# Input transposes, sign products and output copies in another order in an attention and MoE kernel

## The edit

TensorE: in a step the sign products of the next pair and the weighing of V come ahead of the transposes of the next pair's Q and K. ScalarE: the casts of turned Q and K move from the steps `u` 0 and 1 to 1 and 2, ahead of that step's cast of the probabilities; both copies of an output half are made together, ahead of that cast and of the exponential. VectorE: the subtractions for Q and K move from 0 and 1 to 1 and 2, ahead of that for the probabilities; `make_bits` is called at the end of step 4 in place of the beginning of step 5. The slots and semaphores are as before.

```diff
--- before.py
+++ after.py
@@ -554,17 +554,17 @@
                 scores(g)
                 if g >= LAG:
                     turn_probs(g - LAG)
+                if u == 3 and i < NP - 1:
+                    signs(i + 1, False)
+                if u == 4 and i < NP - 1:
+                    signs(i + 1, True)
+                j, part = divmod(g - 8, HT)
+                if j >= 0:
+                    weigh(j, part)
                 if u == 0 and i < NP - 1:
                     turn("Q", i + 1)
                 if u == 1 and i < NP - 1:
                     turn("K", i + 1)
-                j, part = divmod(g - 8, HT)
-                if j >= 0:
-                    weigh(j, part)
-                if u == 3 and i < NP - 1:
-                    signs(i + 1, False)
-                if u == 4 and i < NP - 1:
-                    signs(i + 1, True)
             turn_probs(STEPS - 5)
             weigh(2 * NH - 3, 1)
             turn_probs(STEPS - 4)
@@ -684,9 +684,6 @@
                 lo = D * (j // 2 % 2)
                 act.wait_ge(o_ready, j + 1)
                 act.copy(x_half(j), o_bank(j)[D - lo:2 * D - lo, :])
-
-            def copy_other(j):
-                lo = D * (j // 2 % 2)
                 if j:
                     act.wait_ge(o_done, j)
                 act.copy(o_part[lo:lo + D, :], o_bank(j)[lo:lo + D, :]).then_inc(o_copied, 1)
@@ -706,17 +703,15 @@
             high_turned("K", 0)
             for g in range(STEPS):
                 i, u = g // U, g % U
+                if u == 1 and i < NP - 1:
+                    high_turned("Q", i + 1)
+                if u == 2 and i < NP - 1:
+                    high_turned("K", i + 1)
                 if g % HT == 2 and g >= 11:
                     copy_half((g - 11) // HT)
                 if g >= LAG:
                     high_probs(g - LAG)
-                if u == 0 and i < NP - 1:
-                    high_turned("Q", i + 1)
-                if u == 1 and i < NP - 1:
-                    high_turned("K", i + 1)
                 exponential(g)
-                if g % HT == 2 and g >= 11:
-                    copy_other((g - 11) // HT)
                 if i in (1, 2) and 4 <= u < 7:
                     high_w(i - 1, (u - 4,), 3)
                 if i == NP - 1 and u in (1, 2):
@@ -728,18 +723,15 @@
             high_probs(STEPS - 5)
             high_probs(STEPS - 4)
             copy_half(2 * NH - 3)
-            copy_other(2 * NH - 3)
             high_probs(STEPS - 3)
             high_probs(STEPS - 2)
             high_probs(STEPS - 1)
             copy_half(2 * NH - 2)
-            copy_other(2 * NH - 2)
 
             act.wait_ge(scores_ready, STEPS)
             for f in range(EARLY, EARLY + 2):
                 high_w(f)
             copy_half(2 * NH - 1)
-            copy_other(2 * NH - 1)
 
             def high_x(g, n, used, done, which=(0, 1)):
 
@@ -909,17 +901,17 @@
             make_bits(0)
             for g in range(STEPS):
                 i, u = g // U, g % U
-                if u == 5 and i < NP - 1:
-                    make_bits(i + 1)
                 evacuate(g)
                 if g % HT == 0 and g:
                     reciprocals(g // HT - 1)
+                if u == 1 and i < NP - 1:
+                    low_turned("Q", i + 1)
+                if u == 2 and i < NP - 1:
+                    low_turned("K", i + 1)
                 if g >= LAG:
                     low_probs(g - LAG)
-                if u == 0 and i < NP - 1:
-                    low_turned("Q", i + 1)
-                if u == 1 and i < NP - 1:
-                    low_turned("K", i + 1)
+                if u == 4 and i < NP - 1:
+                    make_bits(i + 1)
             reciprocals(2 * NH - 1)
             low_probs(STEPS - 5)
             low_probs(STEPS - 4)
```

## The computation

```python
q_bits = (np.einsum('bhsd,dk->bhsk', q, proj) > 0)
k_bits = (np.einsum('bhsd,dk->bhsk', k, proj) > 0)
mask = q_bucket[:, :, :, None] == k_bucket[:, :, None, :]
scores = np.where(mask, scale * np.matmul(q, k.transpose(0, 1, 3, 2)), -1e9)
attn = np.exp(scores - np.max(scores, axis=-1, keepdims=True))
attn = attn / (np.sum(attn, axis=-1, keepdims=True) + 1e-09)
x = np.matmul(attn, v)                       # then [1536, 512]
x = (1.0 / (1.0 + np.exp(-(x @ w_gate))) * (x @ w_val)) @ w_out
h = x @ w_in                                 # [1536, 2048]
out = np.where(h >= 1, h, np.where(h <= -1, 0.0, (h + 1) ** 2 / 4)) @ w_out2
```

## Where the time went without the edit

| | |
|---|---|
| time, median of 3 runs | 839.4 us (837.92 to 844.09) |
| profiled execution, its own time | 839.4 us |
| profiled execution, span | 837.6 us |
| PE (TensorE matmuls) busy | 803.4 us, 96% |
| ACT (ScalarE) busy | 395.8 us, 47% |
| DVE (VectorE) busy | 374.6 us, 45% |
| POOL (GpSimd) busy | 239.9 us, 29% |
| granted TensorE clock, mean | 0.992 |

### One profiled run, no edit

One profiled execution on the slowest core, in us unless ns is written; L12 is line 12 of the kernel. 1 busy time (PEld: TensorE's weight loads), 2 busy tenths in 40 slices (PEclk: granted clock), 3 DMA queues, 4 the chain that ended last, 5 costly groups with the idle time before them and its releaser, 6 DMA issues.

```text
span 837.6 us, 10601 instructions
## 1 busy us (share of the span) xinstructions
PE 803.4 (96%) x3984; PEld 689.4 (82%) x3984; DVE 374.6 (45%) x615; ACT 395.8 (47%) x642; POOL 239.9 (29%) x242
## 2 busy tenths in 40 slices
PE   3699999999998999999999999999999999999998
PEld 2589989999987878888888888888888888888886
DVE  2387888888875231131111311115433443344333
ACT  1289898899896533221111223324433443344332
POOL 0256786576668564100000014441200000000000
PEclk9799999999999999999999999999999999999999
DMA  4987636754520242100000002321000100010001
GB/s 98 227 160 159 141 74 142 155 108 92 136 80 1 74 140 90 50 1 1 1 0 1 1 26 76 126 85 41 1 1 1 50 1 1 1 50 1 1 1 50
DMA packets 62978, 51.15 MB, mean 61 GB/s; under 512 B 29008, under 2 KB 52304, under 8 KB 62800
## 3 DMA queue, kind: packets, MB, share of 16 engines
q1 hardware_dynamic: 62928, 50.48, 24.6%
HBM read 27.27 MB, written 3.15 MB: 36 GB/s over the span
## 4 chain that ended last, share of the span: by engine, by line
PE 81%; POOL 4%; SPq 4%; ACT 3%; DVE 3%; issue 2%; DMA 1%; POOLq 0%; ACTq 0%
PE ps L524 16%; PE ps L526 16%; PE ps L525 16%; PE ps L637 5%; PE ps L639 5%; PE ps L638 5%; PE ps L504 5%; PE ps L517 3%; PE ps L518 3%; PE ps L492 2%; PE ps L495 2%; SPq L265 2%; POOL arena L407 1%; POOL probs L399 1%; PE ps L464 1%
## 5 line engine op out<-in xcount | busy, mean ns | idle before, releaser
L524 PE MATMUL ps<-xh,arena 128*128 128x512 f32 x480 | 187.0, 390 | 0.0
L526 PE MATMUL ps<-xh,arena 128*128 128x512 f32 x480 | 186.9, 389 | 0.0
L525 PE MATMUL ps<-xl,arena 128*128 128x512 f32 x480 | 186.8, 389 | 0.0
L407 POOL TENSOR_TENSOR arena<-stage,arena 128x1024 fp32r<-128x1024 f32 (+2 forms) x32 | 81.4, 2552 | 243.8 <-ACT arena L701 243.6
L935 DVE TENSOR_TENSOR gate<-ps,gate 128x512 f32<-128x512 f32 x36 | 24.9, 692 | 205.0 <-ACT gate L757 205.0
L897 DVE TENSOR_TENSOR body<-ps,body 128x768 fp32r<-128x768 f32 x96 | 91.7, 956 | 35.8 <-ACT body L675 34.6
L524 PEld LDWEIGHTS ps<-xh,arena 128*128 128x128 f32 x480 | 90.1, 188 | 18.8 <-issue 0.2
L526 PEld LDWEIGHTS ps<-xh,arena 128*128 128x128 f32 x480 | 90.1, 188 | 18.7
L525 PEld LDWEIGHTS ps<-xl,arena 128*128 128x128 f32 x480 | 90.1, 188 | 18.6
L757 ACT ACTIVATE gate<-ps 128x512 f32<-128x512 f32 x36 | 21.5, 598 | 173.4 <-PE ps L526 172.9
L886 DVE TENSOR_SCALAR_CACHE_REDUCE probs<-ps 128x768 f32<-128x768 f32 x96 | 91.2, 950 | 13.7 <-PE ps L495 13.1
(11 more groups left out here) (81 smaller groups left out, 1170.1 us busy)
## 6 DMA issues: line engine op xcount, KB each, us to landing
stage<-in_moe_w_out_dram SPq DMA_DIRECT2D x28, 256.0 KB, 3.3
body<-qh SPq DMA_DIRECT2D x32, 192.0 KB
body<-kh SPq DMA_DIRECT2D x32, 192.0 KB
stage<-in_moe_w_in_dram SPq DMA_DIRECT2D x16, 256.0 KB, 2.8
qn<-in_q_dram SPq DMA_DIRECT2D x16, 192.0 KB, 4.3
kn<-in_k_dram SPq DMA_DIRECT2D x16, 192.0 KB, 5.5
body<-ql SPq DMA_DIRECT2D x16, 192.0 KB
body<-kl SPq DMA_DIRECT2D x16, 192.0 KB
```

What stands on the lines that cost most here:

```text
L524: pe.matmul(dst, wh, ah, start=start, stop=False)
L525: pe.matmul(dst, wh, al, start=False, stop=False)
L526: return pe.matmul(dst, wl, ah, start=False, stop=stop)
```

## Measured

The kernel now needs 1.1% more time.

The changed kernel takes 849.73 us, median of 7 runs (848.2 to 853.98), beside 842.24 us for the kernel before in 7 runs (837.92 to 844.09). The ratio is 1.0108, 95% interval 1.0085 to 1.0133: slower by about 9.1 us (0.0108 x 842.24). The two medians alone lie 7.5 us apart, a ratio of 1.0089, which is inside that interval; the means of the same runs are 850.4 and 841.3 us, 9.2 us apart. The kernel before stood at 839.4 us in its first three runs, on which the prediction was built.

A forecast was written before the change was run, and what follows sets the result against it. The prediction took TensorE as the limiting engine, with only 5.0 us of waits from 60 to 270 us to give back. It summed 839.4 - 1.5 + 1.0 = 838.9 us, range 834.5 to 843.5 us.

The forecast's parts named there:

- the 1 us put on: Attention stage: added time for some of the 32 output copies losing about 0.1 us and K's later split holding score matmuls.
- some of the L492 waits may go: Score matmuls, 3.6 us of waits from 60 to 270 us: some may vanish with the later Q and K splits; unsized.
- K's slot: PSUM slot of the turned K: its later split may hold a score matmul once a pair; no separate size.
- The 1.5 us taken off: Attention stage: time saved by filling the Q transposes' wait at each pair's start, perhaps also some score matmul waits.
- The gain it forecast: Start of each pair: weighing matmuls placed ahead fill the Q transposes' slot wait, longest 0.3 us, sum 0.7 us.
- the delay of 0.47 us: ScalarE's second output copy ahead of the probabilities' cast: takes 0.47 us, pushes the subtraction's end from 141.84 to about 142.3.
- The 0.1 us of room: Between the delayed subtraction's end, about 142.3, and the score matmul at 142.43: about 0.1 us left, absorbing most delay.
- The strongest way to slower: Where casts are already late, 32 second copies each stop TensorE most of 0.47 us: up to 15 us, near 850 us; over 1% slower 0.08.

## Looking back

### Why the prediction was wrong

- **The main cause.** The attention stage goes through the heads in pairs, twelve steps to a pair; three PSUM slots are taken in turn, and each is free again when VectorE has subtracted the rounded part of what lies in it or evacuated it. The change moves the ScalarE casts and VectorE subtractions of the turned Q and K from steps 0 and 1 to steps 1 and 2. Q then waits on ScalarE behind an exponential and on VectorE behind the evacuation of the next scores, and the transposes of K, which need the slot freed by it, start 0.42 us late; the scores of step 3 wait 0.57 us in the same way for K. The steps 1 and 2 of a pair took 3.59 and 2.88 us in place of 2.85 and 2.08. With these casts and subtractions put back alone the kernel took 843.5 us, 1.003 times the one before, against 1.0108: 6.6 of the 9.1 us. Moved alone, they cost 1.0154.
- **What failed.** The step of the sum that failed is the 1 us put on. The prediction took the later split first as a possible gain ("some of the L492 waits may go, since the split of the Q and K slots now comes in a later step"; L492 is the first line of the score matmuls) and then put 1 us on for the delayed copies and for K's slot together, and nothing for Q's. A later split frees a slot later, and no run shows a wait that it took from the score matmuls. The term was mis-sized: with TensorE's new order and the merged copies in place, the moved casts cost 1.16 us a pair (30.38 against 29.22), about 7 us over six pairs, where 1 us in all was allowed. The 1.5 us taken off did not come either: no kernel of these runs was faster than the one before.
- **How it could have been read.** In the trace of before:

```profile
150.22 0.95 DVE L866 SCALAR_TENSOR_TENSOR ql<-ps,qh 128x768 fp32r<-128x768 f32 x1
...
151.08 0.95 DVE L886 TENSOR_SCALAR_CACHE_REDUCE probs<-ps 128x768 f32<-128x768 f32 x1
...
151.31 0.85 PE L464 MATMUL ps<-ident,kn 128*128 128x128 f32 x6
```

The low part of Q starts at 150.22 and the K transposes at 151.31, 0.14 us after that subtraction's end (150.22 + 0.95). In the changed kernel about the same 0.15 us lie between the subtraction (159.52 + 0.95) and the transposes that wait for it (160.62), so there was nothing to spare before. The evacuation of the next scores started at 151.08, behind it. An evacuation takes 0.95 us on VectorE: to put it ahead of Q's subtraction had to push that past the K transposes by most of a microsecond or more. With the casts and subtractions moved alone, the K transposes waited 1.4 us; in the changed kernel the weighing matmuls, 0.7 us of ready work, now come ahead of them and fill a part. The prediction looked at the slot of the probabilities and not at this one.
- **The gain it forecast is there, and is small.** The Q transposes no longer wait for their slot: step 0 went from 3.16 to 2.77 us. But the transposes put behind the weighing of V, alone, made the kernel 1.0028 times as long, because what is gained in step 0 (0.52 us) is given back in steps 1 to 3. The later transposes make ScalarE's work later: in step 3 the second output copy started 1.84 us after the step's first score matmul in place of 1.28, and the sign products, which want its bank, waited for it. What lengthened steps 1 and 2 was not taken apart.
- **The copies.** Forecast was that the delay of 0.47 us is mostly absorbed. It was: the merge alone cost 0.25 us a steady pair, not 0.47 us at each of the 32 copies, though at 1.0043 it is not nothing. The 0.1 us of room that the prediction read between the subtraction and the score matmul was none: in the trace of before 0.14 us also pass between a subtraction's end and the work that waits for it (148.33 to 148.47). The strongest way to slower in the prediction was that the copies stop TensorE for most of 0.47 us each, which would end near 850 us. It named about the right time by the wrong cause, which is luck: put apart again in the changed kernel, the copies gave back 1.6 us (1.0108 - 1.0089).
- **Not forecast at all.** The sign products, put ahead of the weighing, run into their wait for the output copy. TensorE's new order alone costs 1.0066; step 3 was 4.27 us. In the changed kernel this wait is gone, and so it is when only the merged copies or only the moved casts stand beside the new order (1.0030 and 1.0089). So the parts do not add up: each of the three alone is slower (1.0154, 1.0066, 1.0043), all three together are 1.0108, and what one part costs depends on the others. The moved casts cost 1.54% alone, 0.78% beside the new order and the merged copies, and 0.23% (1.0089 - 1.0066, 0.06 us in a steady pair) beside the new order with the copies apart, where they only take the place of the wait for the copy.
- **The three slots and the fixed order.** All of this hangs on engines that take their work in program order. The Trainium skill, "PSUM — Partial Sum Buffer", section "Engine vs sequencer instructions", says that the queues of ScalarE, VectorE and GpSimd are strict FIFO. The trace agrees. With the casts put back, ScalarE stood still for 0.55 us until the K transposes let it start the cast of K at 156.56, although the exponential that comes next in its program had its input when the evacuation ended at 156.13 (155.18 + 0.95).

The range, 834.5 to 843.5 us, was too narrow for this reason: its upper end leaves 4.6 us above the forecast of 838.9, less than 0.8 us of new wait in each of six pairs, and the changed kernel lost 1.3 us in one (30.38 against 29.06).

### What to carry to other kernels

When an engine that is 96% busy takes turns over few buffers, write down for each buffer when it is freed and when it is next wanted, from the trace. A move that puts one 0.95 us instruction of another engine ahead of the freeing one can cost most of that or more, each time, if there is no time to spare: here step 1 grew by 1.4 us with the move alone, and by 0.6 us where the weighing of V filled a part. Sum it over how often it is met. A wait that is filled by reordering is a gain only if the work that now comes later wasn't feeding the next link; and parts of a reordering are to be timed singly as well as together, since one can take away the wait that another brings, and a cost that is read off with the others in place is not the cost alone.

### What the runs showed of the hardware

The start of the attention stage varied between profiled executions in a way that no single part of the change explains. From the first score matmul to those of step 1 of the second pair it was 38.5 us in the kernel before and 38.0 us in the changed kernel with its output copies put apart again, which has the other two parts of the change; in the other six kernels, that with TensorE's new order alone among them, it was 40.8 to 42.6 us. In the changed kernel TensorE stood still there for the codes that a DMA brings, and then ran slower (timeline of TensorE, 58 to 61 us):

```profile
58.69 0.75 PE L492 MATMUL ps<-body 128*128 128x384 f32 x2 [3.66 <-DMA body<-codes]
59.23 0.84 PE L495 MATMUL ps<-body 76*128 76x384 f32 x2
59.87 1.48 PE L504 MATMUL ps<-ident,probs 128*128 128x128 f32 x6
```

Six transposes took 1.48 us, where they take 0.82 us in the steady steps, and the step that starts at 58.69 took 4.32 us, where the same step of the next pair took 2.92. The granted clock agrees; windows of the changed kernel (stretch, length, busy of PE, PEld, DVE, ACT and POOL, PEclk, DMA share, GB/s):

```profile
50.00:56.00 6.00, 5.03 (x33) 4.53 (x31) 4.57 (x10) 5.54 (x10) 2.68 (x3) 1.00 0.90 150
56.00:60.00 4.00, 1.31 (x5) 1.22 (x6) 0.55 (x1) 0.49 (x2) 0.20 (x1) 0.88 0.37 108
60.00:64.00 4.00, 4.00 (x23) 3.87 (x22) 2.02 (x5) 2.43 (x4) 2.56 (x3) 0.70 0.04 13
```

A mean of 0.70 in the last window means that TensorE stood at its lower level, 1.2 of 2.4 GHz, for a part of it, right after the 3.66 us in which it had nothing to do. In the kernel before this wait was 0.5 us and the clock stayed at 1.00 from 50 to 64 us. The Trainium skill, "TensorE: Matmul & The Clock Gate", section "What's actually happening", says that the clock is lowered when the engine has been idle and comes back with activity; the trace agrees: 1.00, 0.88 and 0.70 above. The length of the wait alone does not tell in these traces whether the clock falls: behind 2.79 us of it, with the casts put back, it read 0.73 from 60 to 64 us, and behind 2.98 us, with the casts moved alone, it stayed at 1.00 from 56 to 68 us. Why the codes arrive later in some executions stays open: each kernel has one profiled execution, so it can't be told whether it goes with the kernel or with the execution, and the measured ratios are accounted for without it.
